# Three early tiles of a routed block: one list transfer for their places, a semaphore for each gather, and the last output's products put in another order

## The chip, the core and the metric

The kernel runs on one core of one Trainium2 chip. The metric is the device time of one execution in microseconds; the median of three runs is compared. Matrix products run on TensorE (PE), elementwise work on VectorE (DVE), ScalarE (ACT) and GpSimd (POOL), and transfers are issued from SyncE (SP) and POOL. Each engine works through its own queue in program order and waits on semaphores that other engines or transfers raise. A transfer raises its semaphore by 16 when it has landed.

## The reference

Three layers follow one another, all in float32:

```python
attn = softmax(block_causal(q @ k.T / 8)) @ v           # 4 batches, 8 heads, 576 places, 64 wide
x = attn laid out as 2304 tokens x 512
h = x @ w_in                                            # 512 -> 2048
x2 = (h - tanh(h)) @ w_out                              # 2048 -> 512
# routed layer
do_compute = x2 @ w_skip > 0
logits = x2 @ w_gate ; e = argmax(logits) ; gate = softmax(logits)[e]
out = x2 ; out[do_compute] += gate * (relu(x2 @ w1[e]) @ w2[e])    # 8 experts, 512 -> 1024 -> 512
```

Each float32 product is made of three products of rounded parts: high by high, high by low, low by high.

## The kernel before, in words

**Attention** (to about 197 us) goes over 16 pairs of heads and leaves its result transposed in `x_t`.

**The dense layer** (197 to 602 us) takes the 2304 tokens in five chunks: four of 512 tokens and a last one of 256. In a chunk, a loop over f runs over 16 slices of the 2048 hidden columns. `hidden(c, f)` is 12 products on PE; ACT then takes the tanh (line 795), DVE forms g = h - tanh h, its high half `g_hi` and its low half `g_lo` (lines 1099, 1101, 1103), and `output(c, f)` (line 1378) is 12 more products, `w_out` by g, that add up in four PSUM banks. PE's order is hidden(f), output(f - 2), and at the end of a chunk output(14), output(15). Both use the helper `three` at line 1361. The first three chunks give their result by rows, the fourth and the fifth transposed.

**Routing.** DVE picks each token's expert and its place, and POOL scatters records (token number, gate; 8 bytes) into `lists` in DRAM with an indirect DMA for each 128 tokens (line 580, `list_tokens`). Each expert's list starts `LIST` places after that of the one before.

**The early tiles.** The routed layer begins with `EARLY` = 3 tiles of 128 tokens of the expert with the most tokens among the first 2048. In the last chunk DVE orders the experts at f = 7 (`order_experts`) and at f = 8 works out where the three tiles' records stand in `lists` (`order_tiles`, lines 1072 to 1087), and raises `early_ready`. POOL waits for the fourth chunk's lists and stored rows (line 585), clears `xg_third` (line 596), then loads each of the three places into a register (line 600, which calls `number`, line 392) and starts a transfer of 128 records (line 601), waits for all three (line 602), and gathers the three tiles' rows from `out` by three indirect DMAs (line 604), which raise one semaphore, `early_xg`. PE turns the first tile between output(14) and output(15) of the last chunk: `turn_early` (line 1486) waits for all three gathers, and `turn_xe` (line 1483) makes four transposes. The other two tiles are turned some 11 and 18 us later.

**What follows on the other engines.** ACT copies `xe_hi` out of PSUM and after output(15) the last chunk's result (`rest_t`); it also makes the high half of the first expert's weights from `w_half` (line 681), and DVE the low half (line 1212). PE then runs `first_product(0, 0)` (lines 1539, 1544), and routes the last 256 tokens. DVE's `bases` ends at line 1147 (`tab_base`), and with it POOL starts a loop of its own that runs beside PE's: fetch the records of a later tile (line 621), gather its rows (line 628), keep them (line 640), and scatter a finished tile to `out` (line 644), each waited for before the next. PE, ACT and DVE loop over the tiles beside it, `second_product` (lines 1564, 1569) being the end of a tile.

**SP** loads the expert weights (line 485, `load_half`) in pieces of 512 KB, at most two in flight; the first expert's two halves from 578 us on, each later one when the work has come far enough.

The functions that the change touches:

Of the kernel before, what the change touches and what calls it, by code (L numbers as in the profile page):

```python
# [16 lines left out]
F32 = mybir.dt.float32  # L17
F32R = mybir.dt.float32r
I32 = mybir.dt.int32
U32 = mybir.dt.uint32  # L20
ALU = mybir.AluOpType
# [3 lines left out]
P = 128  # L25


def routed_transformer_block(
# [15 lines left out]
    NE, _, F2 = moe2_w1.shape  # L44
# [5 lines left out]
    KC = DM // P  # L50
    FT = F1 // P
# [4 lines left out]
    RT = P  # L56
    NR, NR_REST = CH // RT, REST // RT
    F2T = F2 // P
    MAXT = TOK // P
    NTAB = MAXT + NE + 3  # L60
    EARLY, O_HALF = 3, 15

    LIST = TOK + P
    SLOTS = NE * LIST
# [82 lines left out]
    def placer(at):  # L147
        where = [at]

        def place(name, shape, dt):  # L150
            n = 1
            for d in shape[1:]:
                n *= d
            t = nc.alloc_sbuf_tensor_at(name, shape, dt, offset=where[0])
            where[0] += (4 * n + 31) // 32 * 32
            return t
        return place

    sb = placer(WI_AT)
    wi_hi, wi_lo = sb("wi_hi", [P, KC, F1], F32R), sb("wi_lo", [P, KC, F1], F32R)  # L160
    wo_hi, wo_lo = sb("wo_hi", [P, FT, DM], F32R), sb("wo_lo", [P, FT, DM], F32R)
# [20 lines left out]
    tile_k = sb("tile_k", [1, NE, MAXT], F32)  # L182
    tile_j = sb("tile_j", [1, NTAB, NE], F32)

    o_cnt, o_max, o_d, o_arg = sb("o_cnt", [1, NE], F32), sb("o_max", [1, 1], F32), sb("o_d", [1, NE], F32), sb("o_arg", [1, 1], F32)
    o_one, o_key, o_pos, o_code = sb("o_one", [1, NE], F32), sb("o_key", [1, NE], F32), sb("o_pos", [1, NE], F32), sb("o_code", [1, NE], F32)
    o_w, o_early, o_base = sb("o_w", [1, NE], F32), sb("o_early", [1, NE], F32), sb("o_base", [1, EARLY], F32)
    o_real, o_j = sb("o_real", [1, EARLY], F32), sb("o_j", [1, NTAB], F32)
    o_pm, o_pp, order = sb("o_pm", [1, NE, NE], F32), sb("o_pp", [1, NE, NE], F32), sb("order", [1, NE], I32)
    early_base, rec_early = sb("early_base", [1, EARLY], I32), sb("rec_early", [P, EARLY, 2], I32)  # L190
    upto = sb("upto", [1, NE, NE], F32)
    sb = placer(WORK_AT)
    X_HI_AT = WORK_AT
# [12 lines left out]
    sb = placer(X_HI_AT)  # L206
# [4 lines left out]
    sb = placer(B_AT)  # L211
# [6 lines left out]
    sb = placer(WORK_AT)  # L218
# [9 lines left out]
    sb = placer(WI_AT)  # L228
# [3 lines left out]
    sb = placer(WORK_AT)  # L232
# [17 lines left out]
    sb = placer(X2_AT + 4 * KC * REST)  # L250
    he_hi = sb("he_hi", [P, F2T, P], F32R)
    x_keep = sb("x_keep", [P, RING, DM], F32)
    sb = placer(RAW_AT)
# [12 lines left out]
    lists = nc.dram_tensor("lists", [SLOTS + P, 2], I32).ap()  # L266
# [10 lines left out]
    with ctx:  # L277
        def sem(name):
            return ctx.enter_context(nc.semaphore(name))
# [6 lines left out]
        acc_ps = psum[:, 0:2048].rearrange("p (d n) -> p d n", d=KC)  # L286
# [35 lines left out]
        tanh_done, g_done, g_hi_done, g_lo_done = sem("tanh_done"), sem("g_done"), sem("g_hi_done"), sem("g_lo_done")  # L322
# [10 lines left out]
        listed = sem("listed")  # L333
        counted, tab_ready = sem("counted"), sem("tab_ready")
        counted_early, o_step, order_ready, base_ready = sem("counted_early"), sem("o_step"), sem("order_ready"), sem("base_ready")
        early_in, early_xg, early_zero = sem("early_in"), sem("early_xg"), sem("early_zero")
        first_columns, early_ready = sem("first_columns"), sem("early_ready")
        w_piece = [sem("w_piece0"), sem("w_piece1")]
        w_ready, w_hi, w_split = sem("w_ready"), sem("w_hi"), sem("w_split")
# [23 lines left out]
        def tokens(c, last):  # L363
            return REST if last else CH

        def g_at(buf, f, last):
            if last:
                return buf[:, f // 2 % 2, REST * (f % 2):REST * (f % 2) + REST]
            return buf[:, f % 2, :]
# [21 lines left out]
        def number(eng, ap, most):  # L391
            return eng.value_load(ap, min_val=0, max_val=most)  # L392
# [111 lines left out]
        def _(pool):  # L504
# [88 lines left out]


            pool.wait_ge(rows_stored, 16 * NR * (NCH - 1))
            pool.memset(xg_early[EARLY - 1][:], 0.0).then_inc(early_zero, 1)
            pool.wait_ge(early_zero, EARLY)
            pool.wait_ge(early_ready, 1)
            for i in range(EARLY):
                at = number(pool, early_base[0:1, i:i + 1], SLOTS)  # L600
                pool.dma_start(rec_early[:, i, :], lists[bass.ds(at, P)]).then_inc(early_in, 16)
            pool.wait_ge(early_in, 16 * EARLY)
            for i in range(EARLY):
                pool.indirect_dma_start(
                    out=xg_early[i][:], out_offset=None, in_=out[0:TOK - REST],
                    in_offset=bass.IndirectOffsetOnAxis(ap=rec_early[:, i, 0:1].bitcast(U32), axis=0),
                    bounds_check=TOK - REST - 1, oob_is_err=False,
                ).then_inc(early_xg, 16)

            pool.wait_ge(g_used, FT * NCH)  # L610
            pool.memset(xg[:], 0.0).then_inc(xg_zero, 1)
# [260 lines left out]
        def _(dve):  # L872
# [162 lines left out]
            def o_stepper(base):  # L1035

                at = [0]

                def step(ins):
                    at[0] += 1  # L1040
                    ins.then_inc(o_step, 1)
                    dve.wait_ge(o_step, base + at[0])
                return step
# [25 lines left out]
            def order_tiles():  # L1069
                step = o_stepper(O_HALF)  # L1070

                step(dve.memset(o_w[:], float(NE)))
                step(dve.tensor_tensor(o_w[:, 0:NE - 1], o_code[:, 0:NE - 1], o_code[:, 1:NE], ALU.subtract))
                step(dve.tensor_scalar(o_w[:], o_w[:], float(LIST), None, ALU.mult))

                step(dve.tensor_tensor(o_real[:], tile_k[:, 0, 0:EARLY], o_max[:].to_broadcast([1, EARLY]), ALU.is_lt))
                step(dve.memset(o_early[:], 0.0))
                step(dve.tensor_scalar(o_early[:, 0:1], o_max[:], float(EARLY * P), None, ALU.min))
                step(dve.tensor_scalar(o_arg[:], o_code[:, 0:1], -float(LIST), float(SLOTS), ALU.mult, ALU.add))
                step(dve.tensor_tensor(o_base[:], tile_k[:, 0, 0:EARLY], o_arg[:].to_broadcast([1, EARLY]), ALU.add))  # L1080
                step(dve.tensor_scalar(o_base[:], o_base[:], -float(SLOTS), None, ALU.add))
                step(dve.tensor_tensor(o_base[:], o_base[:], o_real[:], ALU.mult))
                step(dve.tensor_scalar(early_base[:], o_base[:], float(SLOTS), None, ALU.add))
                dve.sem_inc(early_ready, 1)
                step(dve.tensor_tensor(o_w[:], o_w[:], o_early[:], ALU.subtract))
                step(dve.tensor_tensor(o_arg[:], o_arg[:], o_early[:, 0:1], ALU.add))
                step(dve.scalar_tensor_tensor(o_j[:], tile_j[:, :, 0], float(P), o_arg[:].to_broadcast([1, NTAB]), ALU.mult, ALU.add))
# [161 lines left out]
        def _(pe):  # L1249
# [108 lines left out]
            def three(dst, pairs_of, first, last):  # L1358

                for n, (w, m) in enumerate(pairs_of):  # L1360
                    mm = pe.matmul(dst, w, m, start=(first and n == 0), stop=(last and n == 2), skip_group_check=True)  # L1361
                return mm
# [16 lines left out]
            def output(c, f, first, last, to_rest=False):  # L1379

                w = tokens(c, last)
                pe.wait_ge(g_hi_done, FT * c + f + 1)
                pe.wait_ge(g_lo_done, FT * c + f + 1)
                if first:
                    pe.wait_ge(raw_used, PAIRS + f + 1)
                if f == 0 and not first:
                    pe.wait_ge(x2_out, KC * c)
                if f == 0 and first:

                    pe.wait_ge(g_done, 2)  # L1390
                gh, gl = g_at(g_hi, f, last), g_at(g_lo, f, last)
                if last or to_rest:
                    for d in range(KC):
                        wh, wl = wo_hi[:, f, P * d:P * d + P], wo_lo[:, f, P * d:P * d + P]
                        mm = three(acc_ps[:, d, 0:w], ((wh, gh), (wh, gl), (wl, gh)), f == 0, f == FT - 1)
                else:
                    for t in range(NR):
                        th, tl = gh[:, RT * t:RT * t + RT], gl[:, RT * t:RT * t + RT]
                        wh, wl = wo_hi[:, f, :], wo_lo[:, f, :]
                        mm = three(acc_ps[:, t, :], ((th, wh), (tl, wh), (th, wl)), f == 0, f == FT - 1)  # L1400
                mm.then_inc(g_used, 1)

            turn_keys(0, 0)
# [75 lines left out]
            def turn_xe(k, rows):  # L1479
                if not (isinstance(k, int) and k == 0):  # L1480
                    pe.wait_ge(xe_low, k)
                for kk in range(KC):
                    last = pe.transpose(xe_ps[:, P * kk:P * kk + P], rows[:, P * kk:P * kk + P], ident[:])
                last.then_inc(xe_turned, 1)

            def turn_early(i):
                pe.wait_ge(early_xg, 16 * EARLY)
                turn_xe(i, xg_early[i])

            def chunk(c, first, last, to_rest=False):  # L1490
# [138 lines left out]
```

## Time and profile before

| | |
|---|---|
| median of 3 runs | 799.75 us (798.41 to 800.69) |
| the profiled execution's own time | 798.25 us |
| its span, first to last instruction | 796.7 us |
| PE busy | 778.5 us (98% of the span) |
| DVE busy | 502.2 us (63%) |
| ACT busy | 297.4 us (37%) |
| POOL busy | 251.3 us (32%) |
| TensorE clock granted | 0.998 of full |

The busy times are those of one profiled execution. PE is busy nearly throughout, so that time can only come off where PE waits, where its work gets shorter, or at the two ends. Matmuls overlap one another: the end of one stands later than the start of the next, and the distance of two starts is what a matmul costs in a stream. "POOLq" in a chain of waits is the time of POOL's own sequencer (registers, DMA issue), and "issue" is time for which the profile shows no cause.

### The profile page before, as it was taken

The page shows a single profiled execution, that of the slowest core. Times are in us where ns is not written, and L with a number is a line of the kernel's source. Part 1 is how long each engine was busy: PE and PEld are TensorE (multiplying, and loading weights), DVE is VectorE, ACT ScalarE, POOL GpSimd, SP SyncE. Part 2 cuts the span into 40 slices and gives each one's busy share as a digit, 9 for nine tenths or more (in the row PEclk, how much of TensorE's full clock was granted, in tenths as well). Part 3 has the DMA queues.
Part 4 walks back from the last instruction along what each step waited for, and adds up shares of the span by engine and source line. Part 5 has one row for each costly group of instructions (what it writes and reads, how often), then busy time and mean ns, then how long its engine had stood idle before and what let it go on. Part 6 is the DMA issues. An engine that isn't in the chain of part 4 may idle for free.

```text
span 796.7 us, 14950 instructions
## 1 busy us (share of the span) xinstructions
PE 778.5 (98%) x4600; PEld 606.1 (76%) x4601; DVE 502.2 (63%) x1242; ACT 297.4 (37%) x738; POOL 251.3 (32%) x307
## 2 busy tenths in 40 slices
PE   6999999999999999999999999999999999999996
PEld 3555556555888888888888888888997888888885
DVE  4887888776543276665766566754557565656653
ACT  3676777676101121113011221112226254655642
POOL 4767676766870000002000100002221233333333
PEclk9999999999999999999999999999999999999999
DMA  8333444321337250001000010000172375565564
GB/s 169 87 94 92 107 117 101 90 73 42 103 83 2 2 172 0 1 1 53 0 0 0 0 54 1 0 1 1 54 196 82 112 242 203 197 220 183 186 213 145
DMA packets 88154, 69.27 MB, mean 87 GB/s; under 512 B 66962, under 2 KB 66962, under 8 KB 88104
## 3 DMA queue, kind: packets, MB, share of 16 engines
q1 hardware_dynamic: 83160, 62.93, 29.7%
q0 software_dynamic: 3760, 5.38, 2.0%
q8 instruction: 30, 0.49, 0.4%
q10 hardware_dynamic: 1184, 0.30, 0.2%
q14 instruction: 20, 0.16, 0.1%
HBM read 62.97 MB, written 8.84 MB: 90 GB/s over the span
## 4 chain that ended last, share of the span: by engine, by line
PE 69%; DMA 16%; issue 6%; DVE 3%; POOL 3%; POOLq 2%; ACT 0%; SPq 0%; DVEq 0%
PE psum L1361 46%; DMA xg<-out_dram,rec_next 7%; PE psum L1309 7%; PE psum L1331 7%; PE psum L1280 6%; DMA out_dram<-y_rows,rec_now 4%; PE psum L1265 3%; DMA out_dram<-y_rows,rec_early 2%; POOL rec_next L626 1%; DMA xg_third<-out_dram,rec_early 1%; DMA lists<-rec,slot_i 1%; POOLq L392 1%; PE psum L1453 1%; DVE neg_max L897 1%; DMA q_rows<-in_q_dram 1%
## 5 line engine op out<-in xcount | busy, mean ns | idle before, releaser
L795 ACT ACTIVATE g<-psum 128x512 f32<-128x512 f32 (+1 forms) x80 | 44.4, 555 | 306.9 <-PE psum L1361 306.9
L1099 DVE TENSOR_TENSOR g<-psum,g 128x512 f32<-128x512 f32 (+1 forms) x80 | 51.0, 637 | 157.3 <-ACT g L795 157.1
L580 POOL DMA_INDIRECT lists<-rec,slot_i x18 | 18.7, 1038 | 331.5 <-DVE slot_i L1033 327.5
L555 POOL TENSOR_SCALAR probs<-probs,row_inv 128x384 f32<-128x384 f32 (+2 forms) x96 | 99.0, 1040 | 59.6 <-DVE row_inv L904 59.6
L1361 PE MATMUL psum<-x_hi,wi_hi 128*128 128x512 f32 x256 | 100.1, 391 | 0.0
L1361 PE MATMUL psum<-x_hi,wi_lo 128*128 128x512 f32 x256 | 99.7, 389 | 0.0
L1361 PE MATMUL psum<-x_lo,wi_hi 128*128 128x512 f32 (+1 forms) x256 | 99.6, 389 | 0.0
L698 ACT ACTIVATE probs<-psum,neg_max 128x576 f32<-128x576 f32 (+2 forms) x144 | 74.5, 526 | 20.5 <-DVE neg_max L897 17.5
L1129 DVE TENSOR_TENSOR we<-w_half,we x96 | 59.5, 690 | 33.5 <-ACT we L681 33.5
L1361 PE MATMUL psum<-wo_hi,g_hi 128*128 128x512 f32 x192 | 74.9, 390 | 0.1
L1361 PE MATMUL psum<-wo_lo,g_hi 128*128 128x512 f32 x192 | 74.7, 389 | 0.0
L1361 PE MATMUL psum<-wo_hi,g_lo 128*128 128x512 f32 x192 | 74.7, 389 | 0.0
L897 DVE TENSOR_REDUCE neg_max<-psum 128x1 f32<-128x576 f32 (+2 forms) x144 | 63.0, 484 | 18.0 <-PE psum L1309 17.9
L681 ACT ACTIVATE we<-w_half (+1 forms) x112 | 60.1, 620 | 31.1 <-PE psum L1544 27.8
L1309 PE MATMUL psum<-kt,qt 64*64 64x64 f32 (+7 forms) x640 | 60.7, 440 | 0.8 <-DVE qt L883 0.5
L1539 PE MATMUL psum<-we,xe_hi 128*128 (+1 forms) x240 | 61.0, 396 | 0.0
L1564 PE MATMUL psum<-we,he_hi 128*128 (+1 forms) x240 | 58.8, 397 | 0.7 <-DVE y_rows L1195 0.7
L1331 PE MATMUL psum<-pt,v_rows 128*64 128x320 f32 (+4 forms) x448 | 56.2, 370 | 0.5 <-DVE pt L891 0.5
L1103 DVE TENSOR_TENSOR g_lo<-g,g_hi 128x512 fp32r<-128x512 f32 (+1 forms) x80 | 54.5, 681 | 2.8
L1361 PEld LDWEIGHTS psum<-x_hi,wi_lo 128*128 128x128 f32 x256 | 48.0, 188 | 10.1
L1361 PEld LDWEIGHTS psum<-x_hi,wi_hi 128*128 128x128 f32 x256 | 48.1, 188 | 9.9 <-issue 0.2
L1361 PEld LDWEIGHTS psum<-x_lo,wi_hi 128*128 128x128 f32 x256 | 48.1, 188 | 9.9
(229 smaller groups left out, 1488.0 us busy)
## 6 DMA issues: line engine op xcount, KB each, us to landing
w_half<-in_moe_w_dram SPq DMA_DIRECT2D x64, 512.0 KB, 4.3
q_rows<-in_q_dram SPq DMA_DIRECT2D x32, 144.0 KB, 3.0
out_dram<-x_rows SPq DMA_DIRECT2D x18, 256.0 KB, 2.1
k_rows<-in_k_dram SPq DMA_DIRECT2D x30, 144.0 KB, 3.3
v_rows<-in_v_dram SPq DMA_DIRECT2D x32, 128.0 KB, 2.3
w_raw<-in_moe_w_in_dram SPq DMA_DIRECT2D x16, 256.0 KB, 3.6
w_raw<-in_moe_w_out_dram SPq DMA_DIRECT2D x16, 256.0 KB, 2.6
wide_x<-w_rows SPq DMA_DIRECT2D x4, 256.0 KB, 5.3
```

Source lines behind the costliest of these rows:

```text
L555: pool.tensor_scalar(p, p, row_inv[:, j, m:m + 1], None, ALU.mult).then_inc(short_normed, 1)
L681: return act.activation(dst, src, ACT.Copy)
L698: act.activation(probs[:, PROB_AT[i]:PROB_AT[i] + BLK * (i + 1)], scores(i), ACT.Exp, bias=neg_max[:, i:i + 1], accum_out=row_sum[:, j, m: ...
L897: dve.tensor_reduce(neg_max[:, i:i + 1], scores(i), AX_X, ALU.max, negate=True).then_inc(maxed, 1)
L1099: dve.tensor_tensor(g_f, h_at(f, first, last), g_f, ALU.subtract).then_inc(g_done, 1)
L1103: dve.tensor_tensor(g_at(g_lo, f, last), g_f, g_at(g_hi, f, last), ALU.subtract).then_inc(g_lo_done, 1)
L1129: ins = dve.tensor_tensor(lo, w_half[:, bass.ds(h % 2, 1), cols].rearrange("p o n -> p (o n)"), hi, ALU.subtract)
L1309: mm = pe.matmul(scores(i)[BLK * g:BLK * g + BLK, lo:hi], qt[own, u % 2, BLK * i:BLK * i + BLK], kt[own, u % 2, lo:hi], start=True, stop=T ...
L1331: mm = pe.matmul(dst[own, :], v_rows[0:k, u % 2, c, own], pt[0:k, u % 2, at:at + step * (n - 1) + 1:step, own], start=first, stop=last, sk ...
L1361: mm = pe.matmul(dst, w, m, start=(first and n == 0), stop=(last and n == 2), skip_group_check=True)
L1539: pe.matmul(dst, xe_hi[:, kk, :], weights(h, part, F2 * kk + 512 * n), start=(kk == part == 0), stop=False, skip_group_check=True)
L1564: pe.matmul(y_ps, he_hi[:, t, :], weights(h, part, DM * t), start=(t == part == 0), stop=False, skip_group_check=True)
```

## The change

It has two parts. **The early tiles:** `early_base` is one place, not three, and DVE's seven steps around it (one of them `o_real`, which sent a tile past the end of the list to an empty place) become three and a copy, four steps fewer. POOL loads that one place and starts one transfer of 3 x 128 records; the clearing of `xg_third` stands behind it. Each gather raises a semaphore of its own, and PE waits for its own tile's gather only. **The output:** in all slices the order of the three products is high by high, low of w by high of g, high of w by low of g; and in the last slice (f = 15) of each chunk, the eight products with g's high half run first over the four banks, then PE waits for `g_lo_done`, then the four with g's low half run.

```diff
-            pool.memset(xg_early[EARLY - 1][:], 0.0).then_inc(early_zero, 1)
-            pool.wait_ge(early_zero, EARLY)
             pool.wait_ge(early_ready, 1)
-            for i in range(EARLY):
-                at = number(pool, early_base[0:1, i:i + 1], SLOTS)
-                pool.dma_start(rec_early[:, i, :], lists[bass.ds(at, P)]).then_inc(early_in, 16)
-            pool.wait_ge(early_in, 16 * EARLY)
+            at = number(pool, early_base[0:1, 0:1], SLOTS - LIST)
+            pool.dma_start(rec_early[:], lists[bass.ds(at, EARLY * P)].rearrange("(t p) c -> p t c", p=P)).then_inc(early_in, 16)
+            pool.memset(xg_early[EARLY - 1][:], 0.0).then_inc(early_zero, 1)
+            pool.wait_ge(early_zero, EARLY)
+            pool.wait_ge(early_in, 16)
             for i in range(EARLY):
                 pool.indirect_dma_start(
...
-                ).then_inc(early_xg, 16)
+                ).then_inc(early_xg[i], 16)
...
-                step(dve.tensor_tensor(o_real[:], tile_k[:, 0, 0:EARLY], o_max[:].to_broadcast([1, EARLY]), ALU.is_lt))
...
-                step(dve.tensor_tensor(o_base[:], tile_k[:, 0, 0:EARLY], o_arg[:].to_broadcast([1, EARLY]), ALU.add))
-                step(dve.tensor_scalar(o_base[:], o_base[:], -float(SLOTS), None, ALU.add))
-                step(dve.tensor_tensor(o_base[:], o_base[:], o_real[:], ALU.mult))
-                step(dve.tensor_scalar(early_base[:], o_base[:], float(SLOTS), None, ALU.add))
+                step(dve.tensor_copy(early_base[:], o_arg[:]))
                 dve.sem_inc(early_ready, 1)
...
                 pe.wait_ge(g_hi_done, FT * c + f + 1)
-                pe.wait_ge(g_lo_done, FT * c + f + 1)
+                if f < FT - 1:
+                    pe.wait_ge(g_lo_done, FT * c + f + 1)
...
+                def pairs(n):
+                    if last or to_rest:
+                        wh, wl = wo_hi[:, f, P * n:P * n + P], wo_lo[:, f, P * n:P * n + P]
+                        return (wh, gh), (wl, gh), (wh, gl)
+                    th, tl = gh[:, RT * n:RT * n + RT], gl[:, RT * n:RT * n + RT]
+                    return (th, wo_hi[:, f, :]), (th, wo_lo[:, f, :]), (tl, wo_hi[:, f, :])
+                if f < FT - 1:
+                    for n in range(KC):
+                        mm = three(acc_ps[:, n, 0:w], pairs(n), f == 0, False)
                 else:
+                    for n in range(KC):
+                        for a, b in pairs(n)[0:2]:
+                            pe.matmul(acc_ps[:, n, 0:w], a, b, start=False, stop=False, skip_group_check=True)
+                    pe.wait_ge(g_lo_done, FT * c + f + 1)
+                    for n in range(KC):
+                        a, b = pairs(n)[2]
+                        mm = pe.matmul(acc_ps[:, n, 0:w], a, b, start=False, stop=True, skip_group_check=True)
...
             def turn_early(i):
-                pe.wait_ge(early_xg, 16 * EARLY)
+                pe.wait_ge(early_xg[i], 16)
                 turn_xe(i, xg_early[i])
```

## Rows read from the trace of the kernel before

**Rows 1.** Busy time by engine in stretches: us, busy (x instructions) per engine, clock, DMA share, GB/s.
```profile
597.80:600.00 2.20, 0.23 (x2) 0.03 (x1) 1.43 (x3) 0.00 (x0) 0.00 (x0) 1.00 1.04 392
620.30:790.60 170.30, 169.63 (x828) 140.89 (x826) 99.75 (x172) 85.60 (x163) 59.73 (x96) 1.00 0.59 198
```

**Rows 2.** Waits of PE: who waited for whom, us in total, times, longest.
```profile
PE psum L1483 <- DMA xg_third<-out_dram,rec_early: 2.0, 1, 2.0
```

**Rows 3.** Timeline of PE around the first early tile: start, us, what.
```profile
597.75 0.28 PE L1361 MATMUL psum<-g_hi,wo_lo 128*128 128x256 f32 x1
600.02 0.66 PE L1483 MATMUL psum<-ident,xg_first 128*128 128x128 f32 x4 [1.98 <-DMA xg_third<-out_dram,rec_early]
601.93 2.00 PE L1539 MATMUL psum<-we,xe_hi 128*128 128x512 f32 x8
```

**Rows 4.** Timeline of POOL from the lists' landing to the gathers.
```profile
582.08 0.53 POOL L596 MEMSET xg_third<- 128x512 f32 x1 [4.69 <-DMA lists<-rec,slot_i]
584.14 0.59 POOL L601 DMA_DIRECT2D rec_early<-lists  x1 [1.54 <-issue]
586.47 0.53 POOL L601 DMA_DIRECT2D rec_early<-lists  x1 [0.58 <-issue]
591.50 1.08 POOL L604 DMA_INDIRECT xg_first<-out_dram,rec_early  x1 [4.50 <-DMA rec_early<-lists]
```

**Rows 5.** Chain of waits, two transfers and output(15): start, us, what.
```profile
586.47 4.17 DMA rec_early<-lists
594.23 5.75 DMA xg_third<-out_dram,rec_early
...
600.67 1.43 PE psum L1361 x12
```

**Rows 6.** DMA issues: count, KB each, median us from issue to landing.
```profile
xg_first<-out_dram,rec_early POOLq DMA_INDIRECT x1, 5.8
w_route<-in_moe_w_skip_dram SPq DMA_DIRECT2D x1, 2.0 KB, 4.5
```

**Rows 7.** Timeline of DVE, ACT and SP around the first early tile.
```profile
596.40 0.42 DVE L1103 TENSOR_TENSOR g_lo<-g,g_hi 128x256 fp32r<-128x256 f32 x1
596.74 2.49 DVE L1212 TENSOR_TENSOR we<-w_half,we 128x512 fp32r<-128x512 f32 x4
600.71 0.60 ACT L681 ACTIVATE xe_hi<-psum 128x512 fp32r<-128x512 f32 x1 [3.05 <-PE psum L1483]
607.61 2.18 ACT L681 ACTIVATE we<-w_half 128x512 fp32r<-128x512 f32 x4
595.10 2.02 SPq L485 DMA_DIRECT2D w_half<-in_moe_w_dram  x2
```

**Rows 8.** Timeline of DVE at the last slice of the fourth chunk.
```profile
543.38 0.69 DVE L1103 TENSOR_TENSOR g_lo<-g,g_hi 128x512 fp32r<-128x512 f32 x1
```

**Rows 9.** Chain of waits just ahead of output(15) in the fourth chunk.
```profile
544.19 0.03 issue
```

**Rows 10.** Timeline of PE in the second chunk: output's first product, then hidden's.
```profile
401.28 0.39 PE L1361 MATMUL psum<-wo_hi,g_hi 128*128 128x512 f32 x1
404.00 0.39 PE L1361 MATMUL psum<-x_hi,wi_hi 128*128 128x512 f32 x1
405.81 0.39 PE L1361 MATMUL psum<-x_hi,wi_lo 128*128 128x512 f32 x1
```

**Rows 11.** Timeline where POOL's own chain starts and ends.
```profile
620.12 0.17 DVE L1147 TENSOR_SCALAR tab_base<-c_b 1x29 int32<-1x29 f32 x1
788.79 1.03 POOL L644 DMA_INDIRECT out_dram<-y_rows,rec_now  x1 [1.09 <-issue]
791.85 0.75 DVE L1195 SCALAR_TENSOR_TENSOR y_rows<-psum,rec_keep,x_keep 128x512 f32<-128x512 f32 x1 [6.06 <-POOLq L649]
```

**Rows 12.** Chain of waits: the shortest and the longest gather of POOL's own chain.
```profile
659.34 2.65 DMA xg<-out_dram,rec_next
720.69 5.88 DMA xg<-out_dram,rec_next
```

More of the change, by code:

```diff
@@ L186, in routed_transformer_block @@
     o_one, o_key, o_pos, o_code = sb("o_one", [1, NE], F32), sb("o_key", [1, NE], F32), sb("o_pos", [1, NE], F32), sb("o_code", [1, NE], F32)
-    o_w, o_early, o_base = sb("o_w", [1, NE], F32), sb("o_early", [1, NE], F32), sb("o_base", [1, EARLY], F32)
-    o_real, o_j = sb("o_real", [1, EARLY], F32), sb("o_j", [1, NTAB], F32)
+    o_w, o_early, o_j = sb("o_w", [1, NE], F32), sb("o_early", [1, NE], F32), sb("o_j", [1, NTAB], F32)
     o_pm, o_pp, order = sb("o_pm", [1, NE, NE], F32), sb("o_pp", [1, NE, NE], F32), sb("order", [1, NE], I32)
-    early_base, rec_early = sb("early_base", [1, EARLY], I32), sb("rec_early", [P, EARLY, 2], I32)
+    early_base, rec_early = sb("early_base", [1, 1], I32), sb("rec_early", [P, EARLY, 2], I32)
     upto = sb("upto", [1, NE, NE], F32)
@@ L335, in routed_transformer_block @@
         counted_early, o_step, order_ready, base_ready = sem("counted_early"), sem("o_step"), sem("order_ready"), sem("base_ready")
-        early_in, early_xg, early_zero = sem("early_in"), sem("early_xg"), sem("early_zero")
+        early_in, early_xg, early_zero = sem("early_in"), [sem(f"early_xg{i}") for i in range(EARLY)], sem("early_zero")
         first_columns, early_ready = sem("first_columns"), sem("early_ready")
@@ L595, in _ @@
             pool.wait_ge(rows_stored, 16 * NR * (NCH - 1))
+            pool.wait_ge(early_ready, 1)
+            at = number(pool, early_base[0:1, 0:1], SLOTS - LIST)
+            pool.dma_start(rec_early[:], lists[bass.ds(at, EARLY * P)].rearrange("(t p) c -> p t c", p=P)).then_inc(early_in, 16)
             pool.memset(xg_early[EARLY - 1][:], 0.0).then_inc(early_zero, 1)
             pool.wait_ge(early_zero, EARLY)
-            pool.wait_ge(early_ready, 1)
-            for i in range(EARLY):
-                at = number(pool, early_base[0:1, i:i + 1], SLOTS)
-                pool.dma_start(rec_early[:, i, :], lists[bass.ds(at, P)]).then_inc(early_in, 16)
-            pool.wait_ge(early_in, 16 * EARLY)
+            pool.wait_ge(early_in, 16)
             for i in range(EARLY):
@@ L1391, in output @@
                 gh, gl = g_at(g_hi, f, last), g_at(g_lo, f, last)
[L1392 to L1395, printed above, removed]
-                else:
[L1397 to L1400, printed above, removed]
+                def pairs(n):
[7 more added lines that the diff above has]
+                        mm = three(acc_ps[:, n, 0:w], pairs(n), f == 0, False)
+                else:
+                    for n in range(KC):
[5 more added lines that the diff above has]
+                        mm = pe.matmul(acc_ps[:, n, 0:w], a, b, start=False, stop=True, skip_group_check=True)
                 mm.then_inc(g_used, 1)
```

## The prediction

> **What bounds the kernel now.** The shares say little: PE is busy for 98% of the span, so I read PE's waits first. After the opening load there is one that counts: PE's transposes of the first early tile wait 2.0 us, once, for the gather of the *third* tile [rows 2]. The stretches say the same: from 597.80 to 600.00 PE is busy for 0.23 of 2.20 us, in the middle of a stream that has no hole elsewhere, and the clock is full there [rows 1]. Third, the timeline of PE gives the size without the modelled end of a matmul: the last product of output(14) starts at 597.75, and in a stream of 256-column products the next would start 0.12 us later, at 597.87 (the 12 such products of output(15) take 1.43 us, 0.12 each [rows 5]). The transposes start at 600.02 [rows 3]. The hole is 600.02 - 597.87 = 2.15 us.
>
> Fourth, the end. Beside PE, which is busy for 169.63 of the 170.30 us of the tile loop [rows 1], runs POOL's own chain: record, gather, keep, scatter, each waited for. It starts at `tab_base`, 620.12, and it is the one that ends last: the scatter of the last tile but one starts at 788.79, and DVE can write `y_rows` only at 791.85, when that scatter has landed, and what released DVE there is named as POOL, not PE [rows 11]. So two chains run side by side to the end, and time taken out of the one before 620 counts only if both of them start earlier.
>
> **Part one: the place of the wait.** PE waits for all three gathers, the first of which is issued at 591.50 and the last at 594.23 [rows 4, 5]. The first lands 5.8 us after its start, at 597.30 [rows 6]; the third 5.75 after, at 599.98, and 0.04 later PE goes on [rows 3, 5]. With a semaphore for each gather, PE needs only the first: 597.30 is 0.57 us before 597.87. This edit alone takes out the whole 2.15 us, with little to spare.
>
> **Part one: the transfer.** It moves the gathers forward.
> - The clearing of `xg_third`, 0.53 us, no longer stands ahead of the first issue [rows 4]: it would start at 584.14 - 0.54 = 583.60. The clearing then runs while the transfer flies and costs nothing; the gathers wait for it, but it is over at about 584.8.
> - Three issues at 584.14 to 586.47, 1.17 us apart, become one: 2 x 1.17 = 2.33 us off the path, plus two register loads that are inside these distances.
> - The transfer's own flight is the unknown: 384 pieces of 8 bytes in three runs per partition. The lower bound is one of the three now, 4.17 us [rows 5]; nearest above is a transfer of 512 pieces of 4 bytes at 4.5 us, though SP issues it [rows 6]; the far bound is three flights end to end, 3 x 4.17 = 12.5 us. POOL's part of the issue is 0.53 to 0.59 for 128 pieces [rows 4]; three times that would add 1.2. I take 4.5, nearest by the number of pieces: landing at 588.1, the first gather 591.50 - (586.47 + 4.17) = 0.86 after it, at 589.0, in place at 594.8.
>
> That is 3.1 us ahead of PE's 597.87. What it is worth in time is nothing, since the semaphore already covers the wait; it is a cushion. The flight would have to exceed 597.87 - 5.8 - 0.86 - 583.60 = 7.6 us before PE waits at all.
>
> The Trainium skill (DMA: Bandwidth & Descriptors, "Anatomy of one DMA — SWDGE (gpsimd) path") puts a GpSimd-issued transfer at about 2.0 us fixed plus its bytes at 436 GB/s, and says many descriptors can be emitted before that shows. By that, as an estimate, 3 KB would fly 2.0 us; the trace does not agree on the size (4.17 for 1 KB). The sum is the same by either.
>
> Against moving them earlier speaks another rule of the Trainium skill (SBUF — State Buffer, "SBUF: two separate sides"): a GpSimd-issued transfer stands still while a two-port operation of DVE holds the port that they share, since its descriptors can't be written. The earlier issues fall among DVE's steps on g. In the trace all three issues shown, which also fall there, take 0.53 to 1.08 us [rows 4], so no such stop is seen; by the rule one would cost a step of some 0.4 us, as g_lo's [rows 7], inside the cushion.
>
> DVE loses four small steps ahead of `early_ready`. What released POOL there is the landing of the lists, after 4.69 us of idle time [rows 4], so that an earlier `early_ready` is worth nothing.
>
> **What is late next.** If PE turns the first tile at 597.87, everything behind it moves, if its other inputs are there.
> - output(15) needs g_lo(15): done at 596.82 [rows 7]. No wait.
> - first_product would start at 601.93 - 2.15 = 599.78 [rows 3]. It needs DVE's four low pieces of the weights, done at 596.74 + 2.49 = 599.23 [rows 7], 0.55 us before; and `xe_hi`, which follows the transposes (600.71 + 0.60 - 2.15 = 599.16).
> - `rest_t`, the routing of the last 256 tokens, the last lists and `bases` are each started by PE, and move with it.
> - The second half of the first expert's weights comes by SP's clock: its last issue is over at 597.12 [rows 7]; ACT starts on it at 607.61, then at 605.46. That leaves 8.3 us for the flight.
>
> So POOL's chain starts at 620.12 - 2.15 too, and both chains move by the whole.
>
> **Part two: the order of the products.** The number of products and weight loads is the same, 12 for each slice. What can change is the pace. In the second chunk, output's order (weights g_hi, g_lo, g_hi) runs 12 products in 404.00 - 401.28 = 2.72 us, 0.227 each, and hidden's order (the same weights twice, then others) 8 in 1.81 us, 0.226 each [rows 10]. These are the two orders that the change swaps, and they have one pace. I take 0. From both sides: the reading is good to about 1 ns a product, so for the 5 x 16 x 12 = 960 products -1 to +1 us. In the last slice, PE no longer waits for g_lo ahead of the first eight products. In the fourth chunk g_lo is done at 544.07 [rows 8] and PE stands 0.03 us ahead of output(15) [rows 9]; some 0.03 in each of three chunks, 0.1 in all, and nothing in the last chunk, where g_lo is 1 us early.
>
> **The sum.** -2.15 (the hole), -0.1 to 0 (g_lo), 0 (the order, the transfer, DVE). On the profiled execution: 798.25 - 2.15 = 796.1. The median of the runs is 799.75, 1.5 above that execution, and I expect the same distance: 797.6 us.
>
> **The rivals.**
> - *The hole goes and POOL's chain takes the gain back.* Its gathers fly between 2.65 and 5.88 us [rows 12], and it ends last [rows 11]. Its start moves by 2.15, which speaks against this; but one gather or scatter 2 us longer than now, with the loads of weights falling otherwise, would eat the gain: 799.7.
> - *Slower: one long transfer.* The combined transfer with its 8-byte pieces is worked off piece by piece. From a flight of 600.0 - 5.8 - 0.86 - 583.6 = 9.7 us PE starts later than now. At the far bound, 12.5 us, the first tile is in place at 583.6 + 12.5 + 0.86 + 5.8 = 602.8, PE waits 4.9 us and not 2.15, and the time is 799.75 + 2.8 = 802.5. Against it: 512 pieces of 4 bytes in 4.5 us.
> - *The new order costs pace.* 3 ns a product over 960 products is 2.9 us, which would give 797.6 + 2.9 = 800.5. Against it: two orders with one pace.
> - *The first gather flies longer* because it now meets the first half's weights on the DMA engines: up to 3.1 us more is hidden, so this is a case of the forecast and has no chance of its own.
>
> **How the numbers follow.** The forecast has 0.72, the chain that takes the gain back 0.16, the long transfer 0.05, the lost pace 0.04, and 0.03 is left for a gain beyond the sum. A measurement of this kernel tells about 0.3% (2.4 us) from no change: 797.35 is the line. The forecast lies 0.25 us on the near side of it. Its own range is 796.3 to 798.9 (the runs of before differ by 2.3 us among themselves), so that it falls under the line in about half of its cases, 0.5 x 0.72 = 0.36; with the 0.03, and 0.02 for the cases in which the chain's transfers fall shorter, 0.41. Slower takes the long transfer, most of the lost pace: 0.08. The rest, 0.51, is no change that can be told. The range for 8 in 10: 795.9 to 799.8.
>
> **What would show it.** PE's waits no longer hold the 2.0 us for a gather; the transposes of the first tile start 0.12 us after output(14)'s last product, at about 597.8. One transfer `rec_early` of 3 KB, issued near 583.6, landing under 7.6 us later; the first gather near 589. `tab_base` near 618.0 and the end of the span near 794.5. The pace of output's products 0.227 us in both orders. I am wrong if PE waits at the first transposes for the first gather or at first_product for DVE's weights, if `tab_base` moves by less than 2, or if it does move by 2.15 and the span doesn't: then POOL's chain has taken it.

## The result, and the profile after

The changed kernel takes 794.6 us (median of 20 runs); the kernel before, timed beside it, takes 797.75 us (also 20 runs, so the median of 799.75 us known before the change came from three runs that lay high). The ratio is 0.9958, with a 95% interval of 0.9948 to 0.9967: 3.35 us faster (3.15 by the medians). One of the changed kernel's 20 runs, 812.14 us, is a slow one and is left out of the ratio. The forecast was a ratio of 797.6 / 799.75 = 0.9973, 2.15 us, and "no change that can be told" as the likeliest class; by its own line of 0.3% the gain can be told, a case to which it gave 0.41. The direction and the first mechanism were right, the size too small, and the time lies below the stated range. The profiled execution of after took 795.45 us against 798.25, its span 793.8 against 796.7.

PE's waits after, the largest first (who waited for whom, us in total, times, longest):

```profile
PE psum L1259 <- DMA q_rows<-in_q_dram: 6.3, 1, 6.3
PE psum L1274 <- POOL probs L554: 0.8, 3, 0.3
...
PE psum L1570 <- DVE y_rows L1189: 0.5, 1, 0.5
```

The 2.0 us for the third gather [rows 2] have left the list, and no wait of PE behind the attention has taken their place. PE's timeline around the first early tile, after:

```profile
596.05 0.28 PE L1355 MATMUL psum<-g_lo,wo_hi 128*128 128x256 f32 x1
596.17 0.60 PE L1489 MATMUL psum<-ident,xg_first 128*128 128x128 f32 x4
...
598.04 2.00 PE L1545 MATMUL psum<-we,xe_hi 128*128 128x512 f32 x8
```

The transposes start 0.12 us after the last product of output(14), where 2.27 us lay between the two before [rows 3]. And yet the transposes are not 2.15 us earlier than before but 600.02 - 596.17 = 3.85: PE had already come to this place 1.70 us sooner. 0.50 of that lies in the attention, which the change doesn't touch (first product of the dense layer at 191.44 against 191.94), and the other 1.20 lies at the ends of four chunks (section 2 of the experiments shows two of them). POOL, after:

```profile
581.40 0.81 POOL L597 DMA_DIRECT2D rec_early<-lists  x1 [5.72 <-issue]
582.21 0.55 POOL L598 MEMSET xg_third<- 128x512 f32 x1
585.43 1.09 POOL L602 DMA_INDIRECT xg_first<-out_dram,rec_early  x1 [2.67 <-DMA rec_early<-lists]
...
588.14 1.00 POOL L602 DMA_INDIRECT xg_third<-out_dram,rec_early  x1 [0.30 <-issue]
```

One issue in place of three [rows 4], the clearing behind it, and the first gather starts 6.07 us earlier. PE, which sets off the lists, was 1.70 us ahead by then; the other 4.4 us come from the issues, the clearing and the flights. The DMA issues show the flights:

```profile
rec_early<-lists POOLq DMA_DIRECT2D x1, 3.0 KB, 3.1
xg_first<-out_dram,rec_early POOLq DMA_INDIRECT x1, 4.5
xg_second<-out_dram,rec_early POOLq DMA_INDIRECT x1, 3.8
xg_third<-out_dram,rec_early POOLq DMA_INDIRECT x1, 5.9
```

The first gather is in place at 585.43 + 4.5 = 589.9, 6.2 us before PE wants it.

### The profile page after: what moved, and what is told of

It is laid out like the page before. It is cut to its first block, busy times and chain, and to the rows that moved or that the text cites. A ratio compares the mean times of both kernels' runs of the same rounds, so it can differ in the third digit from the quotient of the medians.

```text
span 793.8 us, 14931 instructions
## 1 busy us (share of the span) xinstructions
PE 775.8 (98%) x4600; PEld 606.0 (76%) x4601; DVE 500.9 (63%) x1238; ACT 297.5 (37%) x738; POOL 247.8 (31%) x305
## 4 chain that ended last, share of the span: by engine, by line
PE 73%; DMA 15%; issue 5%; POOL 2%; DVE 2%; POOLq 1%; SPq 0%; DVEq 0%
PE psum L1355 48%; DMA xg<-out_dram,rec_next 7%; PE psum L1325 7%; PE psum L1303 6%; PE psum L1274 6%; DMA out_dram<-y_rows,rec_now 4%; PE psum L1259 3%; DMA out_dram<-y_rows,rec_early 2%; PE psum L1402 1%; DMA lists<-rec,slot_i 1%; PE psum L1459 1%; DMA q_rows<-in_q_dram 1%; POOL rec_next L624 1%; PE psum L1406 1%; POOLq L391 0%
## 5 line engine op out<-in xcount | busy, mean ns | idle before, releaser
L1355 PE MATMUL psum<-wo_hi,g_lo 128*128 128x512 f32 x180 | 70.1, 389 | 0.0
L1355 PE MATMUL psum<-wo_lo,g_hi 128*128 128x512 f32 x180 | 70.1, 389 | 0.0
L1355 PE MATMUL psum<-wo_hi,g_hi 128*128 128x512 f32 x180 | 70.1, 389 | 0.0
```

## The experiments

The main theories are these. A: the change has two gains that add, the hole and a wait at the chunks' ends. Against it B (part two is worth nothing) and C (its gain is one of order and pace). G: a long hole costs more than its length, by way of the clock. E: POOL's own chain keeps back a part of the gain at the end. The texts put ahead of each result were written before it was known; they name the rivals D, F, H and I where these are tested.

**1. Each part alone.** `early_only` is the changed kernel with the old `output`; `output_only` is the kernel before with the new one.

> Part one alone (one transfer of places, a semaphore for each gather, four DVE steps fewer); output's products and waits as before. Theory A (two gains that add: the hole of 2.15 us ahead of the first early tile, and 0.30 us at the end of each of four 512-token chunks): -2.15 us, 0.9973 of before; the starts of PE's products at a chunk's end show the 0.38 to 0.44 us and then 0.31 us steps still. Rival B (part two is worth nothing, part one makes the whole 3.3 us, through the earlier records and gathers): -3.3 us, 0.9958.

Measured: 0.9963 (0.9950 to 0.9977), 796.16 us beside 799.02 of before. The interval, 1.8 to 4.0 us, holds both 2.15 and 3.3, so that the time alone does not decide between A and B.

> Part two alone (new order of the products in all slices, and in slice 15 the eight products with g's high half before the wait for g_lo); the early tiles as before, three transfers and one wait for all gathers. Theory A: 4 x 0.30 = -1.2 us up to the end of the fourth chunk, but the gathers still land when they did by the lists' landing, which is itself started by PE in the last chunk, so the hole stays 2.15 us and the whole is -1.2 us, 0.9985. Rival B: 0, 1.0000.

Measured: 0.9974 (0.9962 to 0.9986), 1.1 to 3.0 us faster. B, which has nothing here, falls. A's 1.2 us is at the edge of the interval; the trace says why its profiled execution did better: its hole was 1.19 us long, and not 2.15, as the third gather came sooner. The two parts by themselves, 2.95 and 2.1 us, add up to more than the 3.35 of the whole. The intervals are wide enough for that; a further reason may be that either part alone shortens some long holes (section 4), which can be gained only once. That is not shown.

**2. What in part two does it.** `order_only` keeps the wait ahead of all twelve products, `split_only` keeps the old order but for slice 15:

```diff
 # order_only, against the kernel before
-                        mm = three(acc_ps[:, d, 0:w], ((wh, gh), (wh, gl), (wl, gh)), f == 0, f == FT - 1)
...
+                    mm = three(acc_ps[:, n, 0:w], pairs(n), f == 0, f == FT - 1)   # high by high, low of w, low of g
 # split_only, against part two
                         hh, lh, hl = pairs(n)
-                        mm = three(acc_ps[:, n, 0:w], (hh, lh, hl), f == 0, False)
+                        mm = three(acc_ps[:, n, 0:w], (hh, hl, lh), f == 0, False)  # slices 0 to 14
```

> Only the order of the three products within each bank is new, in all slices (high by high, low of w, low of g); the wait for g_lo stands ahead of all twelve in every slice, as before. Theory A: 0 (the pace of a product is 0.227 us in either order), the 0.44 us step ahead of output(15) stays. Rival C (the gain of part two is one of pace, 0.7 ns a product over 960 products plus better pull-ahead of weights): -0.7 to -1.2 us and no change at the chunk's end.

Measured: 1.0005 (0.9990 to 1.0021). The order is worth nothing.

> Slices 0 to 14 in the old order; only slice 15 of each chunk runs its eight high products first and waits for g_lo after them. Theory A: the whole of part two, -1.2 us, 0.9985, the steps of 0.38 to 0.44 and 0.31 us at a chunk's end gone. Rival C: near 0, since 900 of 960 products keep the old order.

Measured: 0.9985 (0.9972 to 0.9998), the 1.2 us of A; the interval, 0.2 to 2.2 us, almost reaches C's zero, so the traces must decide. The chunk's end can be read in the timeline of PE. The kernel before, second chunk, the last product of output(14) and the first of output(15), with g_lo's row of DVE:

```profile
368.11 0.39 PE L1361 MATMUL psum<-wo_lo,g_hi 128*128 128x512 f32 x1
368.55 0.47 PE L1361 MATMUL psum<-wo_hi,g_hi 128*128 128x512 f32 x1
368.86 0.39 PE L1361 MATMUL psum<-wo_hi,g_lo 128*128 128x512 f32 x1
...
367.69 0.71 DVE L1103 TENSOR_TENSOR g_lo<-g,g_hi 128x512 fp32r<-128x512 f32 x1
```

The starts lie 0.44 and 0.31 us apart where 0.227 is the pace: g_lo ends at 368.40, PE goes on at 368.55, and the first product behind the wait takes longer too. That is some 0.21 of wait and 0.08 behind it, 0.30 us in all (0.44 + 0.31 - 2 x 0.227). The same place in `order_only`:

```profile
367.59 0.39 PE L1361 MATMUL psum<-wo_hi,g_lo 128*128 128x512 f32 x1
368.03 0.47 PE L1361 MATMUL psum<-wo_hi,g_hi 128*128 128x512 f32 x1
368.33 0.40 PE L1361 MATMUL psum<-wo_lo,g_hi 128*128 128x512 f32 x1
```

and in `split_only`:

```profile
367.76 0.39 PE L1361 MATMUL psum<-wo_lo,g_hi 128*128 128x512 f32 x1
367.99 0.39 PE L1410 MATMUL psum<-wo_hi,g_hi 128*128 128x512 f32 x1
368.21 0.39 PE L1410 MATMUL psum<-wo_lo,g_hi 128*128 128x512 f32 x1
```

0.44 and 0.30 us with the wait ahead, 0.23 and 0.22 with the high products ahead of it. Over a longer stretch the same is seen with hardly any noise. In each chunk but the first PE makes one small group of products, `r_one` by `before`, for the places of the tokens of the chunk before. Between two of these groups one chunk end passes, and between the ones shown here two. The kernel before, then after:

```profile
354.24 0.30 PE L1471 MATMUL psum<-r_one,before 128*128 128x32 f32 x2
529.94 0.30 PE L1471 MATMUL psum<-r_one,before 128*128 128x32 f32 x2
353.46 0.30 PE L1477 MATMUL psum<-r_one,before 128*128 128x32 f32 x2
528.54 0.30 PE L1477 MATMUL psum<-r_one,before 128*128 128x32 f32 x2
```

All traces with the old wait take 175.70 to 175.75 us for this stretch (before twice, `early_only`, `sems_only`, `transfer_only`, `order_only`), all with the split 175.07 or 175.08 (after twice, `output_only`, `split_only`, and all kernels below made from the changed one): 0.31 us for each end. Theory C falls.

**3. What in part one does it.** `sems_only` has three semaphores and keeps the three transfers; `transfer_only` has one transfer and waits for all gathers on one semaphore.

```diff
 # sems_only, against the kernel before
-                ).then_inc(early_xg, 16)
+                ).then_inc(early_xg[i], 16)
...
-                pe.wait_ge(early_xg, 16 * EARLY)
+                pe.wait_ge(early_xg[i], 16)
 # transfer_only, against part one
-                ).then_inc(early_xg[i], 16)
+                ).then_inc(early_xg, 16)
...
-                pe.wait_ge(early_xg[i], 16)
+                pe.wait_ge(early_xg, 16 * EARLY)
```

> Of the whole change only the semaphore for each gather; three transfers of places and their order on POOL as before. Theory A (what PE waits for is the third gather; the first is there in time): no hole, or a few tenths where the first gather lands late; the time as the kernel with all of part one, 0.9963 (-2.9 us). Rival D (the earlier records are needed too, since the lists land late in many executions and the first gather then isn't there either): half of the gain or less, -0.5 to -1.5 us.

Measured: 0.9960 (0.9944 to 0.9976), 1.9 to 4.5 us, and no hole in the trace. D, with its 0.5 to 1.5 us, falls.

> Of part one only the single transfer of places (with the clearing behind it and the four DVE steps fewer); PE waits for all three gathers on one semaphore, as before. In the changed kernel the third gather starts at 588.1 and flies 5.9 us, so it is there at 594.0, 2.2 us before PE wants the first tile. Theory A: no hole, 0.9963 (-2.9 us), the same as all of part one. Rival D': the third gather is late again in part of the executions, -1 to -2 us.

Measured: 0.9967 (0.9955 to 0.9980), no hole either. The interval, 1.6 to 3.6 us, holds A's 2.9 and the upper end of D' (2 us). In its trace the third gather started at 589.66 and flew 5.2 us, until 594.9, and PE's transposes started at 597.13. Each edit by itself takes the whole wait; together they are not worth more. The second is a cushion, as the prediction had it.

**4. What a hole costs.** The traces of `split_only` and `order_only` have holes of 2.83 and 2.90 us, and behind them the granted clock was at 0.50, the lower of its two levels (1.2 GHz). `split_only`, PE in stretches (us, busy (x instructions), clock, DMA share, GB/s; a clock between the two levels, as 0.91, is the mean of a stretch that has both):

```profile
600.00:602.00 2.00, 2.00 (x11) 0.50 0.01 3
602.00:604.00 2.00, 2.00 (x12) 0.91 0.00 0
604.00:606.00 2.00, 2.00 (x14) 1.00 0.00 0
```

The kernel before, whose hole in the profiled execution was 2.15 us:

```profile
600.00:602.00 2.00, 1.98 (x17) 1.00 0.16 57
```

Two kernels put a hole there by intent, the changed kernel with POOL kept busy ahead of the gathers for 10.6 or 8.3 us:

```diff
             pool.wait_ge(early_zero, EARLY)
+            for k in range(18):      # hole_short: 14
+                pool.memset(xg_early[EARLY - 1][:], 0.0).then_inc(early_zero, 1)
+                pool.wait_ge(early_zero, EARLY + k + 1)
             pool.wait_ge(early_in, 16)
```

> The changed kernel with 18 clearings of xg_third more on POOL ahead of the gathers (some 12 us), so that the first tile lands late and PE stands idle for about 4 us before it. Theory G (a hole of about 2.8 us or more also costs clock: two traces with holes of 2.83 and 2.90 us show a granted clock of 0.50 for some 2 to 3 us behind it, those with 2.15 and 1.19 us don't): the changed kernel's time plus the hole plus some 1.5 us, with the granted clock at 0.5 behind the hole. Rival H (the low clock was chance): plus the hole alone, clock 1.00.

Measured: 1.0031 (1.0018 to 1.0044), 800.85 us, some 6 us more than the changed kernel. Its trace:

```profile
598.00:600.00 2.00, 0.00 (x0) 0.76 1.04 384
600.00:602.00 2.00, 1.53 (x7) 0.50 0.47 160
602.00:604.00 2.00, 2.00 (x12) 0.50 0.00 0
604.00:606.00 2.00, 2.00 (x7) 0.54 0.00 0
606.00:608.00 2.00, 2.00 (x13) 1.00 0.00 0
```

The last product of output(14), the first transposes and `tab_base` in it:

```profile
596.51 0.28 PE L1358 MATMUL psum<-g_lo,wo_hi 128*128 128x256 f32 x1
600.47 1.11 PE L1492 MATMUL psum<-ident,xg_first 128*128 128x128 f32 x4 [3.68 <-DMA xg_first<-out_dram,rec_early]
623.00 0.17 DVE L1144 TENSOR_SCALAR tab_base<-c_b 1x29 int32<-1x29 f32 x1
```

> The changed kernel with 14 clearings of xg_third on POOL ahead of the gathers (18 took 10.6 us and made a hole of 3.84 us), so a hole of about 1.5 us. Theory G (a hole of up to 2.15 us costs only itself): granted clock 1.00 behind it, tab_base 20.1 us after the first early transposes, as without a hole. Rival I (any hole here costs clock, in proportion to its length): a granted clock under 1.00 behind it and tab_base 0.5 to 1 us later than that.

Measured (a single run): 796.16 us, a hole of 0.76 us where 1.5 was aimed at, clock 1.00 in every stretch behind it. So short a hole says little against I; the next run says more.

> The kernel before once more, for the size of the hole in another execution. Theory G: where the hole is 2.8 us or more, the granted clock falls to 0.5 behind it and tab_base comes 21.4 to 21.7 us after the first transposes; where it is 2.2 us or less, 20.1 us and clock 1.00. The hole is expected between 1.2 and 2.9 us, the spread of the four traces that have one.

Measured (a single run): 797.35 us, a hole of 1.92 us, clock 1.00 behind it.

The way from the first transposes to `tab_base` on DVE is the same work in all kernels and gives the price. The hole is the distance from the last product of output(14) to the transposes, less the 0.12 us of a full stream:

| kernel | hole, us | clock behind it | transposes to `tab_base`, us |
|---|---|---|---|
| after (twice), early_only, sems_only, transfer_only | none | 1.00 | 20.06 |
| hole_short | 0.76 | 1.00 | 20.11 |
| output_only | 1.19 | 1.00 | 20.12 |
| before_again | 1.92 | 1.00 | 20.11 |
| before | 2.15 | 1.00 | 20.10 |
| split_only | 2.83 | 0.50 | 21.41 |
| order_only | 2.90 | 0.50 | 21.66 |
| hole_long | 3.84 | 0.50 | 22.53 |

A hole of 2.83 us or more came with 1.3 to 2.4 us on top, one of 2.15 or less with no more than 0.06. Nothing between 2.15 and 2.83 was seen, and each hole in one trace only. Theory G holds in its split; its size for `hole_long`, 1.5 us, was too small, 2.4 were measured, as the low clock lasted longer. H and I fall. The rule of the Trainium skill that bears on this (TensorE: Matmul & The Clock Gate, "What's actually happening") is that the clock is at one of two levels, half or full, and drops after the engine has been idle for a while; the traces agree, with 0.50 and 1.00 and a hole ahead of each of the three drops around this place.

How often did the kernel before pay it? Each run has a mean clock. In the 69 runs of before timed beside the experiments, 22 have a mean clock of 0.996 or less and an average time of 799.9 us, 47 have 0.997 or more and 798.0. The 1.9 us between them would be the low clock and the longer hole together. Of the 26 runs of `early_only`, `sems_only` and `transfer_only` none is at 0.996 or less, nor is any of the 20 first runs of the changed kernel or the 10 of `overlap`. But of the 11 runs of `after_again` (section 5) three are, at 795.98, 802.71 and 804.32 us, and no trace of the changed kernel has a hole: a low mean clock can have another cause too, which is not known. A third of the runs at 1.9 us more is 0.6 us in the mean. That the low mean clocks are these holes was seen in traces only for two kernels with before's part one; for before itself it is inferred from the clocks, and not shown.

**5. What the end keeps back.** After's last `y_rows` is released by POOL, as before's was [rows 11], and now stands further behind PE:

```profile
784.63 1.98 PE L1575 MATMUL psum<-we,he_lo 128*128 x8
785.97 1.03 POOL L642 DMA_INDIRECT out_dram<-y_rows,rec_now  x1 [1.09 <-issue]
789.02 0.75 DVE L1189 SCALAR_TENSOR_TENSOR y_rows<-psum,rec_keep,x_keep 128x512 f32<-128x512 f32 x1 [7.12 <-POOLq L647]
```

PE's last product ends at 786.61, `y_rows` starts 2.41 us later. Before, it was 1.15, from this row of PE and the 791.85 of [rows 11]:

```profile
788.72 1.97 PE L1569 MATMUL psum<-we,he_lo 128*128 x8
```

So of the 3.85 us that PE was ahead at 596, the span has 2.9. `overlap` lets POOL start the scatter while the gather flies:

```diff
             with pool.Fori(0, last_tile) as j:
-                fetch_next(j + 3)
-                store(j)
+                wait_apart(pool, xe_turned, j + 3 + EARLY)
+                wait_apart(pool, kept, j + 3)
+                fetch(j + 3)                                  # starts the gather
+                pool.tensor_copy(rec_now[:], rec_keep[:, bass.ds(j % RING, 1), 0]).then_inc(rec_at_hand, 1)
+                wait_apart(pool, rec_at_hand, j + 1)
+                put_start(j + EARLY, rec_now[:])              # waits for y_rows, starts the scatter
+                keep(j + 3)                                   # waits for the gather
+                put_end(j + EARLY)                            # waits for the scatter
```

> The changed kernel, with POOL's loop body put in another order: it starts the scatter of the finished tile while the next tile's gather still flies, then keeps the gathered tile, then waits for the scatter. Theory E (POOL's own chain ends last: DVE's last y_rows waits 2.4 us after PE's last product for the scatter before it, and PE once waits 0.5 us for y_rows): the end comes 2.4 us nearer to PE's last product and the 0.5 us wait goes, -2 to -3 us against the changed kernel, so 0.9925 to 0.9935 of before. Rival F (the end is set by PE and the last scatter; POOL's chain is just beside it): at most -0.5 us, 0.9950 or more.

Measured: 0.9940 (0.9920 to 0.9960), 793.27 us. That is a smaller gain than E's 0.9925 to 0.9935, and the interval holds F's 0.9950 as well, so that the time does not decide. In the trace the last `y_rows` follows PE's last product by 0.40 us (784.46 + 1.97 to 786.83), and what releases DVE there is PE and no longer POOL:

```profile
784.46 1.97 PE L1587 MATMUL psum<-we,he_lo 128*128 x8
786.83 0.75 DVE L1201 SCALAR_TENSOR_TENSOR y_rows<-psum,rec_keep,x_keep 128x512 f32<-128x512 f32 x1 [5.10 <-PE psum L1587]
```

Within the loop POOL now waits for the other engines and not for its own transfers:

```profile
700.75 0.26 POOL L624 COPY rec_next<-rec_ahead 128x2 int32<-128x2 int32 x1 [3.54 <-PE psum L1501]
701.94 1.15 POOL L626 DMA_INDIRECT xg<-out_dram,rec_next  x1 [0.93 <-POOL rec_next L624]
...
707.74 1.03 POOL L642 DMA_INDIRECT out_dram<-y_rows,rec_now  x1 [3.87 <-DVE y_rows L1201]
```

The wait of 0.5 us, which E said would go, is still there: it stands after the loop, where PE has no first product between two tiles.

> The changed kernel once more, beside the next one on one chip: 0.9958 of before as first measured (0.9948 to 0.9967), and a second trace. Theory E (in kernels whose first tile comes in time POOL's chain of transfers ends some 2.4 us behind PE): the last y_rows again more than 2 us after PE's last product. Rival F: by chance in the first trace, then near 1.1 us as in the kernel before.

Measured: 795.43 us (median of 11), 2.3 us under the median of before beside it, but with single runs of 802.7 and 804.3 us among them. The ratio, 0.9992 (0.9964 to 1.0020), would hold no gain at all and nearly the 0.9967 at which the first interval ends; the first measurement, with 20 runs, is the narrower. What made the long runs is not known. Its trace has the last `y_rows` 1.14 us after PE's last product. The 2.41 of the first trace was not a constant, and in that F is right: `early_only` and `sems_only` have 2.3 and 2.4, `transfer_only` and `output_only` 1.3.

> The changed kernel with the scatter started while the gather flies, again, now beside the changed kernel. Theory E: 1.5 to 2.3 us under it (0.9935 to 0.9940 of before), PE's last product followed by y_rows within 0.5 us. Rival F: under 0.5 us.

Measured: 0.9943 (0.9930 to 0.9957), 793.47 us, its five runs within 0.5 us; the last `y_rows` 0.39 us after PE. Against the changed kernel (0.9958) this is 1.2 us, and by the medians 1.1 against its first 20 runs and 2.0 against the 11 beside it. That lies around the lower end of E's 1.5 to 2.3 and above F's 0.5, but the intervals of the two ratios overlap, so the size is not shown by the times. By the traces POOL's chain did keep something back, 0.7 to 2.0 us from one execution to the next (1.14 and 2.41 against 0.39 and 0.40). This kernel has the lowest median of all.

## Why the prediction was wrong

- *The hole.* Right: its place, its cause and its size in the profiled execution, 2.15 us. The prediction took the one execution for all; the holes seen where nothing was added to make them are 1.19 to 2.90 us long.
- *What a hole costs.* The prediction priced it at its length. In about a third of before's runs it seems to cost some 2 us more, a longer hole and low clock together, 0.6 us in the mean (section 4; inferred, not shown). No row of before's trace showed this, as its clock stayed at 1.00.
- *The semaphore alone suffices, the transfer is a cushion.* Right, by `sems_only` and `transfer_only`. The flight was 3.1 us and not 4.5: 384 pieces flew no longer than 128 did (median 3.6 in before, 4.17 for the third). The step was worth nothing either way. A stop of the issue by DVE's work did not show: it took 0.81 us for three times the pieces that took 0.53 to 0.59.
- *What is late next.* Right: no wait of PE took the hole's place, DVE's weights were ready, and `tab_base` moved with PE, by 620.12 - 616.23 = 3.89.
- *g_lo at the chunks' ends.* **This is the step that failed.** "some 0.03 in each of three chunks, 0.1 in all" was 0.28 to 0.32 in each of four, 1.2 us. The row used was the chain's "issue" of 0.03 us [rows 9]. But the chain counts from the *modelled* end of a product, which takes 0.39 us where the next one can start after 0.227; a gap shorter than the difference does not show as idle. The Trainium skill says as much (Perfetto Trace Analysis, "Tensor Engine Instruction (MATMUL, LD_WEIGHTS)"): the end of a TensorE instruction is an estimate and not an observation. The traces agree, 0.39 against 0.227. For the hole the prediction used the starts, and was right; for this wait it did not. The starts of the kernel before show it: in the fourth chunk, too, whose row was read, the two products lie at 543.80 and 544.22, 0.42 us apart and not 0.227. The first chunk was left out, too; its end has the gap as well (280.30 to 280.68).
- *Order of the products: 0.* Right, 1.0005.
- *The sum.* 2.15 + 1.2 + 0.6 = 3.95 us by the pieces, against 3.35 measured (2.6 to 4.2). The difference is inside the interval; POOL's chain, which the prediction named as the one that ends last, can account for it, as it kept back 0.95 us in the first trace after and nothing in the second, but the split of the mean is not shown. That 2.15 and 1.2 alone give just the 3.35 measured is in part luck: the first is the hole of one execution, and two terms of some size are left out of it. In the two traces, which differ by 2.9, PE is 2.15 + 1.20 + 0.50 ahead at 596 and 4.08 at its last product, where `y_rows` stands 1.26 further behind it.
- *The base.* The time was forecast from a median of three runs, 799.75, that lies 2.0 us above that of 20. Of the 3.0 us between 797.6 and 794.6, 2.0 are this and 1.2 the failed step (and 0.2 the rest, the other way). The forecast called this distance from the profiled execution constant, which three runs that differ by 2.3 us could not bear. It is the base that put the time outside the range: from 797.75 the forecast would have been 795.6, and its range would have held 794.6. The failed step is what made the gain itself too small: 2.15 us lies outside the measured 2.6 to 4.2.
- *The rivals.* The long transfer and the lost pace did not happen. The chain that takes the gain back happened in part.

## What to carry to other kernels

Read a wait of TensorE from the distance of two starts, against the pace of the same shape just before it, and not from the idle time that the profile gives: here some 0.3 us was hidden at four places, three of which list 0.03 to 0.06 of idle time and the first none. Where a small wait stands at the end of a long stream, order the work so that what needs the late operand comes last; that cost nothing here, as `order_only` shows. A hole in a full stream should be priced with its spread over executions, since its longer cases can cost clock as well. And a base of three runs should not be trusted to less than they differ by.

## What the runs showed of the hardware

A hole of 2.83, 2.90 or 3.84 us in a stream of products was followed by a granted clock of 0.50 and cost 1.3, 1.6 and 2.4 us beyond its length; holes of 0.76 to 2.15 us cost no more than 0.06 beyond theirs. One GpSimd-issued transfer of 384 pieces of 8 bytes landed in 3.1 us (3.0 to 3.3 in the traces that have it) and kept POOL 0.81 us; those of 128 pieces took 3.2 to 3.9, by the medians of three in each trace, and 0.53 to 0.59. At the four chunk ends of the kernel before, the first product behind the wait is followed by the next after 0.31 us and not 0.227, so that the wait cost 0.08 us more than its length.
